# The MLP behind an attention in nine equal blocks of 256 tokens, with h capped and multiplied in PSUM, instead of one block of 256 and four of 512 with h copied to SBUF

## The edit

All blocks have 256 tokens. A chunk is four tiles of 128 hidden units by 256 tokens, 1024 columns in two PSUM banks, and there are four chunks in a block. On TensorE one rule holds everywhere from block 0's third chunk on: a hidden chunk, then the projection of the chunk two before it. ScalarE's copy of h is gone: VectorE caps h out of PSUM and multiplies it out of PSUM with the tanh, so the banks of chunk c are free for chunk c+2 once that multiply is done. The split gates lie in rings of two halves of a chunk. The y copies are both made when the block's last projection is done, and a y buffer doubles as the buffer of the reciprocals for x. The split of w_out goes by pairs of tiles, four pairs on ScalarE and VectorE and four on GpSimd.

```diff
@@ -72,61 +72,42 @@
 TOKENS = BATCHES * S
 DM = 512
 DF = 2048
-TB = 512
-NB = 5
+TB = 256
+NB = TOKENS // TB
 KC = DM // P
 FT = DF // P
-W_FIRST = 4
...
+CHUNKS = 4
+TWINS = FT // 2
+HALF_T, HALF_M = TB // 2, DM // 2
+BY_VECTOR = 4
+ORDINARY = ((0, 0, 0), (2, 1, 0), (1, 0, 1), (3, 1, 1))
 def first_token(b):
-    return 0 if small(b) else TB * b - (TB - SMALL)
...
+    return TB * b
+def chunk_at(b, c):
+    return CHUNKS * b + c
+def r_segments(b):
+    start, end, cut = first_token(b), first_token(b) + TB, EB * S
+    return [(late, max(start, a), min(end, z)) for late, a, z in ((0, 0, cut), (1, cut, TOKENS))
+            if max(start, a) < min(end, z)]
+def r_loads(b):
+    return 2 * sum(len(r_segments(n)) for n in range(b + 1))
 def due(value):
...
@@ -291,12 +267,11 @@
         raw_second = [wout_raw[:, at:at + 3, :].rearrange("p f d -> p (f d)")[:, 0:4 * SIDE].rearrange(
             "p (h x s) -> p h x s", h=2, x=2) for at in (8, 11)]
...
-        x_first, r_first = [x_raw.rearrange("p c t -> p (c t)")[:, n * KC * SMALL:(n + 1) * KC * SMALL].rearrange(
-            "p (c t) -> p c t", c=KC) for n in range(2)]
-        first_h, first_l = [x_rec.rearrange("p c t -> p (c t)")[:, n * KC * SMALL:(n + 1) * KC * SMALL].rearrange(
-            "p (c t) -> p c t", c=KC).bitcast(F32R) for n in range(2)]
+        xb_h = both("xb_h", [P, KC, TB], F32R)
+        xb_l = both("xb_l", [P, KC, TB], F32R)
+        y_sb = both("y_sb", [P, 2, DM])
+        x_rec = y_sb.rearrange("p t d -> p (t d)").rearrange("p (c t) -> p c t", c=KC)
         one = ExitStack()
@@ -330,14 +305,10 @@
             return top.enter_context(nc.sbuf_tensor(name, shape, dt))
         wout_hi = sb2("wout_hi", [P, FT, DM], F32R)
-        xb_h = sb2("xb_h", [P, KC, TB], F32R)
...
+        m_sb = sb2("m_sb", [P, 2, CHUNKS * TB])
+        gh = sb2("gh", [P, 2, 4, HALF_T], F32R)
+        gl = sb2("gl", [P, 2, 4, HALF_T], F32R)
         ps_h = top.enter_context(nc.psum_tensor("ps_h", [P, 4, 512], F32))
         ps_y = top.enter_context(nc.psum_tensor("ps_y", [P, 4, 512], F32))
...
@@ -457,29 +431,23 @@
                 step(n, n % 2)
             def load_x(b):
-                if b == 1:
...
+                if b > 0:
+                    sp.wait_ge(xb_split, KC * b)
+                sp.dma_start(x_raw[:], xt_d[:, :, first_token(b):first_token(b) + TB].rearrange("c p t -> p c t")
                              ).then_inc(x_loaded, 16)
             def load_r(b):
                 if b == 1:
-                    for e in range(2):
-                        sp.wait_ge(pv_done[e], PAIRS)
+                    sp.wait_ge(x_scaled, KC)
                 elif b > 1:
-                    sp.wait_ge(h_done, units_until(1))
-                    sp.wait_ge(xb_split, KC * (b - 1))
-                dst = (r_first, second_rec)[b] if b < 2 else x_rec
-                start, end, cut = first_token(b), first_token(b) + tokens_of(b), EB * S
+                    for t in range(2):
+                        sp.wait_ge(y_stored[t], 16 * (b - 1))
                 for e in range(2):
-                    for src, a, z, zero in ((r_early, start, min(end, cut), 0), (r_late, max(start, cut), end, cut)):
-                        if a < z:
-                            rows = src[e:e + 1, :, a - zero:z - zero]
-                            sp.dma_start(dst[e * D:e * D + D, :, a - start:z - start],
-                                         rows.to_broadcast([D, KC, z - a])).then_inc(r_loaded, 16)
+                    for late, a, z in r_segments(b):
+                        src, zero = (r_late, EB * S) if late else (r_early, 0)
+                        rows = src[e:e + 1, :, a - zero:z - zero]
+                        sp.dma_start(x_rec[e * D:e * D + D, :, a - first_token(b):z - first_token(b)],
+                                     rows.to_broadcast([D, KC, z - a])).then_inc(r_loaded, 16)
             def store_r(late, e):
                 sp.wait_ge(rt_taken, 2 * late + 2)
...
@@ -589,48 +558,39 @@
                 step(n, n % 2)
             def scale_x(b):
-                x, rec = ((x_first, r_first), (x_raw, second_rec), (x_raw, x_rec))[min(b, 2)]
                 pool.wait_ge(x_loaded, 16 * (b + 1))
-                pool.wait_ge(r_loaded, 32 * (b + 1 + (b >= 3)))
+                pool.wait_ge(r_loaded, 16 * r_loads(b))
                 for k in range(KC):
-                    nc.gpsimd.tensor_tensor(x[:, k], x[:, k], rec[:, k], ALU.mult).then_inc(x_scaled, 1)
+                    nc.gpsimd.tensor_tensor(x_raw[:, k], x_raw[:, k], x_rec[:, k], ALU.mult).then_inc(x_scaled, 1)
+            def split_x(b):
                 pool.wait_ge(x_scaled, KC * (b + 1))
-            def split_first_x():
...
+                if b > 0:
+                    pool.wait_ge(h_done, CHUNKS * b)
                 for k in range(KC):
                     src, hi, lo = x_raw[:, k, :], xb_h[:, k, :], xb_l[:, k, :]
                     nc.gpsimd.tensor_scalar(hi, src, 1.0, 1.0, ALU.mult, ALU.mult).then_inc(xb_hi, 1)
-                    pool.wait_ge(xb_hi, KC * (b - 1) + k + 1)
+                    pool.wait_ge(xb_hi, KC * b + k + 1)
                     nc.gpsimd.tensor_tensor(lo, src, hi.bitcast(F32), ALU.subtract).then_inc(xb_split, 1)
-            def split_w_out(c):
...
+            def weights_of(n, twin):
+                f = slice(2 * twin, 2 * twin + 2)
+                nc.gpsimd.tensor_scalar(wout_hi[:, f], wout_raw[:, f], 1.0, 1.0, ALU.mult, ALU.mult).then_inc(p_hi, 1)
+                pool.wait_ge(p_hi, n + 1)
+                nc.gpsimd.tensor_tensor(wout_lo[:, f], wout_raw[:, f], wout_hi[:, f].bitcast(F32),
+                                        ALU.subtract).then_inc(p_ready, 1)
             step(15, 1)
             step(16, 0)
+            scale_x(1)
             pool.wait_ge(w_out_loaded, 16 * FT)
             for e in range(2):
                 pool.wait_ge(pv_done[e], PAIRS)
-            for c in range(W_FIRST, 8):
-                split_w_out(c)
+            for twin in range(BY_VECTOR, TWINS):
+                weights_of(twin - BY_VECTOR, twin)
             split_x(1)
-            for c in range(8, FT):
-                split_w_out(c)
             for b in range(2, NB):
+                scale_x(b)
                 split_x(b)
@@ -814,82 +774,74 @@
                 step(n, n % 2)
             def hidden(b, c):
-                w = tokens_of(b)
...
+                if isinstance(b, int) and b == 0:
+                    if c == 1:
+                        for e in range(2):
+                            pe.wait_ge(x_taken[e], PAIRS)
+                    elif c > 1:
+                        pe.wait_ge(g_mul, c - 1)
+                else:
+                    pe.wait_ge(g_mul, chunk_at(b, c) - 1)
+                for j in range(4):
+                    f = 4 * c + j
+                    o = hidden_banks(c)[:, j * TB:(j + 1) * TB]
+                    if isinstance(b, int) and b == 0:
+                        pe.wait_ge(w_in_split, f + 1)
+                    for k in range(KC):
+                        if f == 0:
+                            pe.wait_ge(xb_split, KC * b + k + 1)
+                        wh, wl = win_hi[:, k, f * P:f * P + P], win_lo[:, k, f * P:f * P + P]
+                        nc.tensor.matmul(o, wh, xb_h[:, k, :], start=(k == 0), stop=False)
+                        nc.tensor.matmul(o, wh, xb_l[:, k, :], start=False, stop=False)
+                        mm = nc.tensor.matmul(o, wl, xb_h[:, k, :], start=False, stop=(k == KC - 1))
+                mm.then_inc(h_done, 1)
+            def wait_weights(twin):
+                if twin < BY_VECTOR:
+                    pe.wait_ge(w_ready, twin + 1)
+                else:
+                    pe.wait_ge(p_ready, twin - BY_VECTOR + 1)
+            def multiply(o, q, gate, f, start, stop):
+                g_h, g_l = gh[:, q, gate, :], gl[:, q, gate, :]
+                nc.tensor.matmul(o, g_h, wout_hi[:, f, :], start=start, stop=False)
+                nc.tensor.matmul(o, g_h, wout_lo[:, f, :], start=False, stop=False)
+                return nc.tensor.matmul(o, g_l, wout_hi[:, f, :], start=False, stop=stop)
             def project(b, c):
-                w, n, slot = tokens_of(b), FT // chunks_of(b), g_slot(b, c)
...
+                for q in range(2):
+                    twin = 2 * c + q
+                    pe.wait_ge(g_split, 2 * chunk_at(b, c) + q + 1)
+                    if isinstance(b, int) and b == 0:
+                        if twin == 0:
+                            pe.wait_ge(rt_taken, 4)
+                        wait_weights(twin)
+                    elif twin == 0:
+                        pe.wait_ge(y_taken, 2 * b)
+                    for gate, tile, half in ORDINARY:
+                        mm = multiply(ps_y[:, half, :], q, gate, 2 * twin + tile, twin == 0 and tile == 0,
+                                      twin == TWINS - 1 and tile == 1)
+                    mm.then_inc(projected, 1)
             hidden(0, 0)
```

(191 more changed lines are left out.)

87 lines of the change are left out of this document (6 added, 81 removed).

## The computation

```python
batch, n_heads, seq, head_dim = (4, 8, 576, 64)
...
    q_rot, k_rot = (rotate(q), rotate(k))
    scores = scale * np.matmul(q_rot, k_rot.transpose(0, 1, 3, 2))
    scores = scores - np.max(scores, axis=-1, keepdims=True)
    attn = np.exp(scores)
    attn = attn / (np.sum(attn, axis=-1, keepdims=True) + 1e-09)
    return np.matmul(attn, v).astype(np.float32)
...
# x: 2304 tokens x 512, w_in: 512 x 2048, w_out: 2048 x 512
def _moe_ref(x, w_in, w_out) -> np.ndarray:
    h = x @ w_in
    sp = np.where(h > 20.0, h, np.log1p(np.exp(np.minimum(h, 20.0))))
    g = h * np.tanh(sp)
    return (g @ w_out).astype(np.float32)
```

## The kernel as it stood

| | before |
|---|---|
| measured, median of 3 (lowest to highest) | 627.24 us (625.72 to 628.03) |
| profiled execution's span | 625.3 us |
| PE (TensorE matmul) busy | 616.8 us, 99%, 4596 instructions |
| PEld (TensorE weight load) busy | 474.8 us, 76% |
| ACT (ScalarE) busy | 431.6 us, 69% |
| DVE (VectorE) busy | 333.4 us, 53% |
| POOL (GpSimd) busy | 262.1 us, 42% |
| chain that ended last | PE 96% |

### Profiler output for the unedited kernel

The page is one execution under the profiler, slowest core; times in us unless marked ns, Lnnn a source line. Parts: engine busy times, 40 slices in busy tenths (PEclk is TensorE's granted clock), DMA queues, the critical chain, the costliest instruction groups (busy, mean ns, idle before and its releaser), DMA issues.

```text
span 625.3 us, 12063 instructions
## 1 busy us (share of the span) xinstructions
PE 616.8 (99%) x4596; PEld 474.8 (76%) x4596; DVE 333.4 (53%) x577; ACT 431.6 (69%) x699; POOL 262.1 (42%) x220
## 2 busy tenths in 40 slices
PE   8899999999999999999999999999999999999997
PEld 5566666666666689888888888888888888888886
DVE  6687887878878765644433424343243435243342
ACT  5687887877878848848665388666486664687563
POOL 3768787877878399990001530004320006000000
PEclk9899999999999999999999999999999999999999
DMA  5777776777766760500000330000510000100001
GB/s 194 187 224 229 207 222 190 219 229 230 206 188 188 196 176 2 134 18 18 0 1 0 106 97 1 0 1 0 134 67 0 0 0 0 67 0 1 0 0 67
DMA packets 40832, 59.40 MB, mean 95 GB/s; under 512 B 4816, under 2 KB 24912, under 8 KB 40784
## 3 DMA queue, kind: packets, MB, share of 16 engines
q1 hardware_dynamic: 40784, 58.76, 32.1%
HBM read 42.60 MB, written 9.51 MB: 83 GB/s over the span
## 4 chain that ended last, share of the span: by engine, by line
PE 96%; DMA 2%; POOL 1%; DVE 0%; SPq 0%; issue 0%; ACT 0%; POOLq 0%
PE ps_s L754 13%; PE ps_s L682 12%; PE ps_y L858 11%; PE ps_h L835 11%; PE ps_y L857 11%; PE ps_h L834 11%; PE ps_h L833 11%; PE ps_y L859 10%; PE ps_t L722 6%; DMA raw_b<-qk_in 1%; POOL wout_raw L547 1%; PE ps_t L740 1%; DMA qk_b<-qk_a 1%; POOL qk_a L555 0%; DVE raw_b L1050 0%; DVE qk_a L1053 0%
## 5 line engine op out<-in xcount | busy, mean ns | idle before, releaser
L1151 DVE TENSOR_TENSOR h_sb<-h_sb,m_sb 128x1024 f32<-128x1024 f32 x36 | 48.9, 1358 | 145.4 <-ACT m_sb L1005 145.4
L1084 DVE TENSOR_SCALAR_CACHE_REDUCE minus_s<-ps_s 128x576 f32<-128x576 f32 x144 | 106.1, 754 | 29.9 <-PE ps_s L682 27.5
L858 PE MATMUL ps_y<-wout_lo,gh 128*128 128x512 f32 x288 | 113.0, 392 | 0.0
L857 PE MATMUL ps_y<-wout_hi,gh 128*128 128x512 f32 x288 | 112.7, 391 | 0.0
L859 PE MATMUL ps_y<-wout_hi,gl 128*128 128x512 f32 x288 | 112.3, 390 | 0.0
L835 PE MATMUL ps_h<-xb_h,win_lo 128*128 128x512 f32 x256 | 100.8, 394 | 0.0
L994 ACT ACTIVATE h_sb<-ps_h 128x512 f32<-128x512 f32 x72 | 41.9, 595 | 85.2 <-PE ps_h L835 84.8
L834 PE MATMUL ps_h<-xb_l,win_hi 128*128 128x512 f32 x256 | 100.4, 392 | 0.0
L833 PE MATMUL ps_h<-xb_h,win_hi 128*128 128x512 f32 x256 | 99.6, 389 | 0.0
L682 PE MATMUL ps_s<-qk_b,qk_a 64*128 64x288 f32 (+1 forms) x320 | 95.1, 427 | 4.2 <-DMA qk_b<-qk_a 3.1
L933 ACT ACTIVATE prob<-minus_s,neg_max 128x576 f32<-128x576 f32 x128 | 97.7, 767 | 0.2 <-DVE minus_s L1084 0.2
(11 more groups left out here) (78 smaller groups left out, 1075.8 us busy)
## 6 DMA issues: line engine op xcount, KB each, us to landing
raw_b<-qk_in SPq DMA_DIRECT2D x15, 576.0 KB, 5.0
start_t<-qk_in SPq DMA_DIRECT2D x14, 576.0 KB, 5.2
v_st<-v_in SPq DMA_DIRECT2D x32, 160.0 KB, 3.8
x_transposed<-xt SPq DMA_DIRECT2D x64, 72.0 KB, 4.0
y_out<-y_sb SPq DMA_DIRECT2D x18, 256.0 KB, 2.0
qk_b<-qk_a SPq DMA_DIRECT2D x30, 144.0 KB, 2.6
win_raw<-w_in SPq DMA_DIRECT2D x16, 256.0 KB, 5.2
wout_raw<-w_out SPq DMA_DIRECT2D x16, 256.0 KB, 5.3
```

Source lines behind the costliest of these rows:

```text
L857: nc.tensor.matmul(o, g_h, wout_hi[:, f, :], start=(f == 0), stop=False)
L858: nc.tensor.matmul(o, g_h, wout_lo[:, f, :], start=False, stop=False)
L1084: nc.vector.tensor_scalar(minus_s[:, ring(word)], ps_s[:, score_buf(word, m, p), :, 0:SIDE], -1.0, None, ALU.mult, ALU.min, accum_out=neg_ ...
L1151: nc.vector.tensor_tensor(h_sb[:, c % 2, :], h_sb[:, c % 2, :], m_sb[:, c % 2, :], ALU.mult).then_inc(g_mul, 1)
```

## Timing with the edit

Run time went up by 1.7%.

The changed kernel took 636.87 us (636.64 to 637.61, 4 runs) beside 626.48 us for the kernel before (625.65 to 628.03, 4 runs). The ratio is 1.0169, with a 95% interval of 1.0145 to 1.0193: slower by some 10.4 us.

A forecast was written before the change was run, and what follows sets the result against it. TensorE was taken to bound the kernel in the MLP. From 627.2 us, 0.8 less for hidden matmuls, 4.6 more at the head and 0.6 at the end gave 631.6 us, range 628 to 637.

The forecast's parts named there:

- slack used up in steady state: Later blocks: the 2.5 us of slack per chunk goes where GpSimd splits x beside VectorE, once per block; up to 637 us.
- the narrow matmuls start every 0.113 us, so the hidden stage gets 0.8 us shorter: Hidden stage: 768 matmuls of 512 columns become 1536 of 256, mostly in calm stretches; taken as 0.8 us less.
- the 2 us less of this pace: Hidden stage at the old small block's calm pace, 0.113 us a start: from 175.7 to 173.7 us.
- the 4 us more of another: Hidden stage at 0.117 us a start, the whole small block's pace with DMA and weight splits beside it: 4 us more.
- The projections' pace: Projection matmuls on TensorE: the change was said to leave them alone, so no term was given for them.
- The head: Block 0: chunk 2 may start only when chunk 0 is multiplied out of PSUM; TensorE waits some 4.6 us.
- The end: After the last matmul: both y tiles are copied instead of one, another 0.6 us.
- No wait in steady state: Later hidden chunks: 11 us before the banks' next user against about 8.5 us of cap, functions and multiply; no wait.

## Review

### Why the prediction was wrong

**The direction was right and the size wrong.** It forecast 631.6 us, 4.4 us more than the 627.2 before; the measured loss is 10.4 us (626.48 to 636.87). The measured time is near the range's upper end of 637, but not by the way that was given for it, slack used up in steady state: no wait was found there.

**Main cause of the measured outcome: the hidden matmuls went from 512 to 256 columns, twice as many with twice as many weight loads, and 48 of those take 5.66 us where 24 wide ones took 5.50; the projections beside them went from 5.51 to 5.55 us.** Of the 36 hidden chunks 32 were wide before: 32 x 0.16 = 5.1 us, with 1.3 us in the projections and 0.6 us in block 0, narrow in both kernels, about 7 us. Issuing only the hidden matmuls of the old kernel in two halves of 256 gave 5.66 and 5.55 us a chunk and 633.16 us against 627.56; making those of the changed kernel 512 wide again, half as many, with half of the hidden units left out, gave 5.50 and 5.51 us. Running the halves in turn with the same weights changed neither (633.72 against 625.75 us), so it isn't that each adds to the columns just written. Whether the further matmul or its weight load takes the time isn't shown.

**The step that failed: "the narrow matmuls start every 0.113 us, so the hidden stage gets 0.8 us shorter".** The 0.113 us was read from one stretch of the old small block. They start every 5.66/48 = 0.118 us in every chunk from the second block on, and that gives 0.16 x 32 = 5.1 us more for the chunks that were wide, instead of 0.8 less. The 0.8 was a choice between the 2 us less of this pace and the 4 us more of another, 0.117 us averaged over the small block. The second was the nearer, and in part by luck: that average mixes a first chunk at 0.118, three at 0.113, two transposes and the gaps around them. The prediction took the slower pace for contention with DMA and weight splits. That doesn't hold: from 400 to 500 us of the changed kernel 0.118 stands with a DMA share of 0.10, GpSimd busy 17% of the time and no weights left to split.

Two narrow matmuls take 235.8 ns in the steady chunks and a wide one 229.3, 6.5 ns less. The Trainium skill, page "TensorE: Matmul & The Clock Gate", section "Back-to-back issue gap", gives a spacing of columns/2.4 + 2.5 ns for a lone gap and says that the weight loads have a share in the spacing of a stream. By that formula, an estimate, two narrow matmuls cost 2.5 ns more than a wide one and a wide one 216 ns; the measured 6.5 and 229.3 ns decide.

**The projections' pace was taken as untouched.** From the second block on they take 0.04 us more a chunk, 1.3 us in all; with wide hidden matmuls it is 5.51 us again. Why they are slower beside narrow ones stays open.

**The head: nearly the right size, and only half of the mechanism.** The prediction had TensorE wait 4.6 us for the multiply of chunk 0 (its own two times, 236.8 and 241.56 us, are 4.8 apart); the trace shows 2.8 us there, since the multiply began 13.4 us behind the first hidden matmul instead of 14.3 and took 1.23 us instead of 2.0. It missed that the first gates are split late: the casts take 2.6 us instead of 0.43 beside GpSimd's split of w_out, and the first projection's second half comes 0.9 us late. Giving chunk 2 other banks left one wait of 1.8 us, before the first projection, and a granted clock of 0.50 behind it took 1.7 us (635.74 us against 627.56); other banks and a later split by GpSimd together took the MLP from 407.3 to 403.4 us, so the head cost about 3.9 us.

**The end: right to 0.1 us.** The second y copy was put at 0.6 us; from the last matmul's start to the end it is 4.2 us instead of 3.5.

**No wait in steady state: right.** The profile lists none on TensorE after the first projection, so cap and multiply out of PSUM, the rings by pairs of tiles and the shared y and reciprocal buffer cost nothing there. With other banks for chunk 2, GpSimd's later split and hidden matmuls 512 wide (half of the hidden units left out), all else of the change being kept, the ratio to the kernel before is 1.0035.

In sum, for the profiled executions: 7 us of pace, 3.8 of head and 0.7 of end make 11.5 us; 9.5 us are seen between the spans, since the MLP of the changed kernel's profiled execution began 1.9 us earlier (223.33 against 225.22 us). That isn't the change's doing: the kernel before had a granted clock of 0.50 for 3.4 us of its attention in that execution, and the changed kernel had not.

### What to carry to other kernels

When TensorE is busy 99% of the time, as here, more matmuls with their weight loads can have a price even if the columns stay the same: multiply the distance between starts, not the duration, by the count. Look for the same width in more than one place, and if two paces show, forecast with both and don't put the slower one down to its neighbours without a row that shows it. A buffer that is freed later (PSUM read twice instead of copied out) matters first where the pipeline fills, and taking its wait away may only uncover the next late producer. Two executions of one attention can differ by 2 us through the granted clock alone, so compare the length of the part that was changed as well as the span.

### What the runs showed of the hardware that was not expected

- A stream of 256-wide fp32r matmuls with a weight load each has two steady paces, 113.3 and 117.8 ns between starts, at a granted clock of 1.00. Each held through a chunk of 48 without a change. The same instructions of the old small block ran at 118 ns in the first chunk and 113 in the next three in one kernel, and at 113 and then 118 in the kernel with the later blocks split. In the loop over blocks, between 512-wide projections, only the slower pace was seen, 5.66 us for every chunk. What chooses the pace stays open; it changed only where two transposes or a wait stood between two narrow chunks, or a projection did.
- From the second block on, a 512-wide projection after a narrow chunk takes 5.55 us instead of 5.51 for the same 24 matmuls.
- Behind an idle 1.8 us (once) and 2.9 us (once) TensorE's granted clock fell to 0.50 for 3.4 us, and matmuls of 512 columns started 0.43 us apart. In the changed kernel's own profile an idle of 2.8 us at the same place was followed by 1.00.
- In the attention, the same fall at about 25 us came in the four profiled executions in which TensorE had waited 2.1, 2.6, 2.6 and 2.7 us for a load shortly before, and not in the four in which its longest such wait was 0.9 to 1.6 us. With the 1.8 and the 2.8 us above, the length of the wait alone doesn't decide it.
- VectorE's cast of 512 columns took 2.6 us instead of 0.43, and a subtraction 2.75 instead of 0.69, beside GpSimd's split of w_out. With that split moved later they took 0.42 and 0.69.
